# An mLSTM attention and two dense layers on one core: another order of the work ahead of the first product, with maxima spread by transfers and weight slices issued by ACT's queue

## The edit

- The rows of maxima of tiles 0 to 2 come as those of the other tiles do: they are written to DRAM and read back for all partitions (`load_m`, 512 KB a tile). `spread_m`, `pick_m` and their matmuls are gone.
- PE does the scores of tiles 0 to 2 first, with the transposes of the chain of maxima between them, then the products with the values; the state updates of tiles 2 and 3 move into steps 1 and 3 (`FIRST_STATES`), and the tiles of block 1 start at steps 1, 6 and 11 instead of 0, 5 and 10. A tile is finished one step sooner, and behind the step's low part `glo` and weight split.
- The ring has 6 slots for 4, the splits run 6 slices ahead for 4 (`EARLY`), and the low input-weight parts of slices 0 to 5 are made by POOL, not by DVE. Tiles 2 and 3 have buffers of their own for k, v and o.
- The 16 weight slices of the first layer are issued by ACT's queue, between its operations, and no longer by SP's. ACT also adds the 1 of the output gate, which was DVE's.

The diff without declarations, renamed buffers and helpers that only look up a buffer:

```diff
 NEG = -1.0e30
 GR = 5
 LAG = 3
-RING = 4
+RING = 6
+EARLY = 6
+POOL_LO = 6
+FROM_ACT = 11
+BEHIND = 1
+FIRST_STATES = {1: 2, 3: 3}
 SPARE = 6
 X2_STEPS = (7, 9, 11)
...
-    return NF * (g // T - 1) + 5 * (g % T) - (g >= 2 * T)
+    if g < 2 * T:
+        return (1, 6, 11)[g - T]
+    return NF * (g // T - 1) + 5 * (g % T) - 1
...
+        kvo_first = {2: x2_flat[:, at:at + KVO], 3: x2_flat[:, at + KVO:at + 2 * KVO]}
...
+        def load_w(eng, n):
+            slot, loaded, _ = raw_w(n)
+            if n == RING - 3:
+                wait(eng, "s_ps", 4)
+            before = n - RING if n < NF else n - SPARE if n >= NF + SPARE else -1
+            if before >= 0:
+                win_lo_done(eng, before)
+                wait(eng, "wout_lo", before + 1)
+            eng.dma_start(slot, w_all[n // NF, n % NF]).then_inc(loaded, 16)
...
             sp.dma_start(ends[:, 0:2, :], gates_ends).then_inc(s["ends_in"], 16)
-            sp.dma_start(o_of(0), kvo[0, :, DM + H * E:KVO].rearrange("t (h d) -> t h d", d=D)).then_inc(s["o_in_0"], 16)
             load_qk(0)
             sp.dma_start(inner[:, 0:2, :], gates_inner).then_inc(s["inner_in"], 16)
-            sp.dma_start(kvo_t[0][:, 0:DM + H * E], kvo[0, :, 0:DM + H * E]).then_inc(kvo_in[0], 16)
-            load_qk(1)
-            load_kvo(1)
+            sp.dma_start(o_of(0), kvo[0, :, DM + H * E:KVO].rearrange("t (h d) -> t h d", d=D)).then_inc(s["o_in_0"], 16)
             wait(sp, "m_ready", 1)
             sp.dma_start(m_dram[0], ends[0:R, 3, :]).then_inc(s["m_stored"], 16)
+            load_qk(1)
+            load_m(0)
             load_qk(2)
-            for n in range(RING):
-                load_w(n)
+            load_m(1)
+            sp.dma_start(kvo_t[0][:, 0:DM + H * E], kvo[0, :, 0:DM + H * E]).then_inc(kvo_in[0], 16)
+            load_m(2)
+            load_kvo(1)
             load_kvo(2)
             load_qk(3)
+            load_kvo(3)
             load_m(3)
             wait(sp, "m_all_ready", 2)
             sp.dma_start(m_dram[1:CH - 1].rearrange("c r t -> (c r) t"), inner[:, 3, :]).then_inc(s["m_rest_stored"], 16)
             sp.dma_start(m_dram[CH - 1], ends[R:2 * R, 3, :]).then_inc(s["m_rest_stored"], 16)
-            load_kvo(3)
+            load_m(4)
             load_qk(4)
-            load_m(4)
...
             for t in range((BLOCKS - 1) * NF):
-                if t + RING < NF:
-                    load_w(t + RING)
...
+            def keep_last(g):
+                pool.wait_ge(s["masked"], g + 1)
+                nc.gpsimd.tensor_copy(last[:, g, :].unsqueeze(2), wts[g % 3][:, :, P - 1:P]).then_inc(s["last_ready"], 1)
...
+            def split_lo(n):
+                slot = raw_w(n)[0]
+                pool.wait_ge(s["win_hi"], n + 1)
+                whole = slot[:, 0:2 * P].rearrange("p (k n) -> p k n", n=P)
+                nc.gpsimd.tensor_tensor(win[:, n, 3:5, :], whole, f32(win[:, n, 0:2, :]), ALU.subtract).then_inc(s["win_lo_first"], 1)
+                pool.wait_ge(s["win_lo_first"], 2 * n + 1)
+                nc.gpsimd.tensor_tensor(win[REM:P, n, 2, :], slot[REM:P, 2 * P:3 * P], f32(win[REM:P, n, 2, :]), ALU.subtract)\
+                    .then_inc(s["win_lo_first"], 1)
+                pool.wait_ge(s["win_lo_first"], 2 * n + 2)
...
-            mask(1)
-            split_out_lo(0)
-            mask(2)
-            make_wv(1)
-            split_out_lo(1)
+            for g in range(T):
+                mask(g)
+                keep_last(g)
+                if g == 0:
+                    make_wv(0)
+            for n in range(EARLY):
+                if n == 4:
+                    make_wv(1)
+                    mask(T)
+                    keep_last(T)
+                if n < POOL_LO:
+                    split_lo(n)
+                split_out_lo(n)
             make_wv(2)
-            split_out_lo(2)
-            split_out_lo(3)
-            mask(3)
-            make_wv(3)
...
+                        if t == 2:
+                            make_wv(T)
...
+                if g != 2:
+                    wait(act, "x_ready", g - 1)
+                nc.scalar.activation(gate_of(g)[:], o_of(g), ACT.Exp, scale=-1.0).then_inc(s["egate_ready"], 1)
+                act.wait_ge(s["egate_ready"], g + 1)
+                nc.scalar.activation(gate_of(g)[:], gate_of(g)[:], ACT.Copy, bias=1.0).then_inc(s["gplus_ready"], 1)
...
                 if u == 0:
+                    m_loaded(act, g)
                     act.wait_ge(s["a_col_ready"], 1 if c in (0, CH - 1) else 2)
-                if g == 2:
-                    act.wait_ge(s["m_ps"], 4)
...
-                    m = m_banks(g)[u][:, (h - u * HH) * P:(h - u * HH + 1) * P] if g < T else w[:, h, :]
-                    nc.scalar.activation(w[:, h, :], m, ACT.Exp, bias=a_col[:, c, r:r + 1], scale=-1.0).then_inc(s["exp_ready"], 1)
+                    nc.scalar.activation(w[:, h, :], w[:, h, :], ACT.Exp, bias=a_col[:, c, r:r + 1], scale=-1.0).then_inc(s["exp_ready"], 1)
...
+            out_gate(0)
+            act.wait_ge(s["a_ps"], 2)
+            nc.scalar.activation(a_col[:, 1:CH - 1, :].rearrange("p c r -> p (c r)"), A2[:, 0:P], ACT.Copy).then_inc(s["a_col_ready"], 1)
+            for n in range(RING - 3):
+                load_w(act, n)
             exponents(0, 0)
-            out_gate(0)
             exponents(0, 1)
             exponents(1, 0)
             exponents(1, 1)
-            out_gate(1)
-            exponents(2, 0)
-            exponents(2, 1)
-            split_hi(0)
-            split_out_hi(0)
-            first_state(0)
+            for n in range(RING - 3, RING):
+                load_w(act, n)
             act.wait_ge(s["d_ready"], 1)
             nc.scalar.activation(inner[:, 2, :], inner[:, 2, :], ACT.Exp)
             nc.scalar.activation(ends[:, 2, :], ends[:, 2, :], ACT.Exp).then_inc(s["int_exp"], 1)
-            x_hi(0, 0, 0, acc[2])
+            exponents(2, 0)
+            exponents(2, 1)
+            out_gate(1)
             out_gate(2)
-            split_hi(1)
-            split_out_hi(1)
+            for n in range(2):
+                split_hi(n)
+                split_out_hi(n)
+            x_hi(0, 0, 0, A0)
+            for n in range(2, 4):
+                split_hi(n)
+                split_out_hi(n)
+            x_hi(1, 0, 1, A0)
+            first_state(0)
+            for n in range(RING, RING + 3):
+                load_w(act, n)
+            exponents(3, 0)
+            x_hi(2, 0, 2, A0)
+            exponents(3, 1)
             first_state(1)
-            x_hi(1, 0, 1, acc[2])
-            split_hi(2)
-            split_out_hi(2)
-            x_hi(2, 0, 2, acc[2])
-            first_state(2)
-            split_hi(3)
-            split_out_hi(3)
+            for n in range(4, EARLY):
+                split_hi(n)
+                split_out_hi(n)
+            for n in range(RING + 3, RING + 5):
+                load_w(act, n)
             out_gate(3)
-            exponents(3, 0)
-            exponents(3, 1)
...
+                        if t + EARLY < NF:
+                            split_hi(t + EARLY)
+                            split_out_hi(t + EARLY)
+                        if FROM_ACT <= t + RING + EARLY - BEHIND < NF:
+                            load_w(act, t + RING + EARLY - BEHIND)
...
             summed(inner, every)
-            gate_plus(0)
-            gate_recip(0)
             highest(inner, every)
-            weigh(0)
-            gate_plus(1)
-            gate_recip(1)
-            weigh(1)
             dve.wait_ge(s["last_ps"], 1)
...
-            weigh(2)
+            gate_recip(0)
             dve.wait_ge(s["m0_ps"], 1)
...
+            weigh(0)
+            weigh(1)
+            finish(0)
+            weigh(2)
+            gate_recip(1)
             finish(1)
-            x_lo(0, 0, 0, acc[2])
-            gate_plus(2)
+            x_lo(0, 0, 0, A0)
             gate_recip(2)
-            dve.wait_ge(s["a_ps"], 2)
-            nc.vector.tensor_copy(a_col[:, 1:CH - 1, :].rearrange("p c r -> p (c r)"), acc[1][:, 0:P]).then_inc(s["a_col_ready"], 1)
-            split_lo(0)
             finish(2)
-            x_lo(1, 0, 1, acc[2])
-            split_lo(1)
-            x_lo(2, 0, 2, acc[2])
-            split_lo(2)
+            x_lo(1, 0, 1, A0)
+            x_lo(2, 0, 2, A0)
             dve.wait_ge(s["int_ps"], 1)
-            nc.vector.tensor_copy(int_col[:, 1:CH - 1, :].rearrange("p c r -> p (c r)"), A1[:, 0:P])
-            nc.vector.tensor_copy(int_col[:, CH - 1, :], A1[:, P + R:P + 2 * R]).then_inc(s["int_ready"], 1)
-            nc.vector.tensor_copy(decay[:, 1:CH - 1, :].rearrange("d c r -> d (c r)"), A1[0:D, 2 * P:3 * P]).then_inc(s["decay_ready"], 1)
-            split_lo(3)
...
+            for n in range(POOL_LO, EARLY):
+                split_lo(n)
...
-                            gate_plus(g)
                             gate_recip(g)
...
-                        g = tile_at(t, 4)
```

(95 more changed lines are left out.)

180 lines of the change are left out of this document (75 added, 105 removed).

## What the kernel has to compute

```python
for t in range(S):                                   # mLSTM, m starts at -1e30
    m_new = np.maximum(f_gate[:, :, t] + m, i_gate[:, :, t])
    f_stab = np.exp(f_gate[:, :, t] + m - m_new)
    i_stab = np.exp(i_gate[:, :, t] - m_new)
    m = m_new
    C = f_stab[..., None, None] * C + i_stab[..., None, None] * np.einsum('bhd,bhe->bhde', vt, kt)
    n = f_stab[..., None] * n + i_stab[..., None] * kt
    h_tilde = np.einsum('bhde,bhe->bhd', C, qt)
    denom = np.maximum(np.abs(np.einsum('bhd,bhd->bh', n, qt)[..., None]), 1.0)
    y[:, :, t] = h_tilde / denom / (1.0 + np.exp(-o_gate[:, :, t]))
h = x @ moe_w_in                                     # first dense layer, x: 3072 x 320
x = np.maximum(h, 0.0) ** 2 @ moe_w_out
h = x @ moe2_w_in                                    # second dense layer
out = np.where(h > 0.0, h, np.exp(np.minimum(h, 0.0)) - 1.0) @ moe2_w_out
```

## Baseline

| what | value |
|---|---|
| time, median of 3 runs | 877.79 us (877.78 to 878.11) |
| the profiled execution | 878.74 us, span 877.0 us |
| busy: PE, DVE, ACT, POOL | 98%, 59%, 50%, 43% of the span |
| first product of step 0 starts | 50.73 us |
| PE busy in 50 to 70, 70 to 90, 90 to 110, 110 to 130 us | 17.73, 14.79, 16.49, 19.33 us |
| PE busy in 200 to 300 us | 100.00 us |

### Profiler output for the unedited kernel

The page is one execution under the profiler, slowest core; times in us unless marked ns, Lnnn a source line. Parts: engine busy times, 40 slices in busy tenths (PEclk is TensorE's granted clock), DMA queues, the critical chain, the costliest instruction groups (busy, mean ns, idle before and its releaser), DMA issues.

```text
span 877.0 us, 15290 instructions
## 1 busy us (share of the span) xinstructions
PE 858.6 (98%) x5633; PEld 838.5 (96%) x5633; DVE 514.6 (59%) x879; ACT 436.7 (50%) x955; POOL 379.0 (43%) x409
## 2 busy tenths in 40 slices
PE   9996899999999999999999999999999999999998
PEld 7876899999999999999999999999999999999998
DVE  4478888777678587775763764444444444444443
ACT  2274566465565565655734654434444443434343
POOL 2155564454444444543532754333334343433333
PEclk9997999999999999999999999999999999999999
DMA  6265443335354333453402410000000000000000
GB/s 166 82 213 178 133 104 100 99 104 135 90 162 108 101 99 100 108 135 102 130 4 96 117 50 1 16 10 13 11 2 23 1 23 1 24 1 23 1 24 24
DMA packets 21487, 63.86 MB, mean 73 GB/s; under 512 B 3012, under 2 KB 8996, under 8 KB 18852
## 3 DMA queue, kind: packets, MB, share of 16 engines
q1 hardware_dynamic: 21412, 62.88, 25.7%
HBM read 55.61 MB, written 4.03 MB: 68 GB/s over the span
## 4 chain that ended last, share of the span: by engine, by line
PE 91%; DVE 5%; DMA 1%; issue 1%; ACT 1%; POOL 1%; SPq 0%; DVEq 0%; ACTq 0%; POOLq 0%
PE hps L932 39%; PE acc L946 37%; PE att L849 4%; PE att L798 2%; PE att L841 2%; PE att L832 1%; PE att L854 1%; DMA x<-in_w_all 1%; PE acc L819 1%; DVE win L652 1%; PE hps L877 1%; PE att L855 1%; DVE win L651 1%; PE hps L798 0%; PE acc L807 0%
## 5 line engine op out<-in xcount | busy, mean ns | idle before, releaser
L932 PE MATMUL hps<-xth,win 128*128 128x384 f32 x1280 | 351.5, 340 | 2.2 <-DVE xtl L644 1.2
L946 PE MATMUL acc<-wout,ghi 128*128 128x320 f32 x1536 | 348.5, 313 | 0.0
L932 PE MATMUL hps<-xtl,win 128*128 128x384 f32 x768 | 260.2, 339 | 0.0
L946 PEld LDWEIGHTS acc<-wout,ghi 128*128 128x128 f32 x1536 | 259.0, 189 | 0.3 <-POOL glo L377 0.3
L946 PE MATMUL acc<-wout,glo 128*128 128x320 f32 x768 | 238.2, 310 | 0.0
L932 PEld LDWEIGHTS hps<-xth,win 128*128 128x128 f32 x1280 | 230.4, 189 | 3.0 <-DVE xtl L644 1.6
L377 POOL TENSOR_TENSOR glo<-hact,ghi 128x384 fp32r<-128x384 f32 x128 | 130.0, 1016 | 218.6 <-ACT ghi L544 218.6
L370 POOL TENSOR_TENSOR hact<-hact 128x384 f32<-128x384 f32 x128 | 109.5, 855 | 182.1 <-ACT hact L499 180.1
L748 DVE TENSOR_TENSOR glo<-hact,ghi 128x384 fp32r<-128x384 f32 x128 | 81.3, 635 | 116.1 <-POOL hact L370 115.8
L499 ACT ACTIVATE hact<-hps 128x384 f32<-128x384 f32 x128 | 62.7, 490 | 169.9 <-PE hps L932 169.9
L932 PEld LDWEIGHTS hps<-xtl,win 128*128 128x128 f32 x768 | 145.2, 189 | 0.0
(11 more groups left out here) (151 smaller groups left out, 736.3 us busy)
## 6 DMA issues: line engine op xcount, KB each, us to landing
raw<-in_qk SPq DMA_DIRECT2D x20, 960.0 KB, 7.1
kvo<-in_kvo SPq DMA_DIRECT2D x23, 484.0 KB, 7.8
wts<-m_rows SPq DMA_DIRECT2D x21, 512.0 KB, 4.8
x<-in_w_all SPq DMA_DIRECT2D x16, 352.0 KB, 6.4
wts<-in_w_all SPq DMA_DIRECT2D x12, 352.0 KB, 3.0
out_x<-hsum SPq DMA_DIRECT2D x16, 160.0 KB, 1.9
state_rows<-state SPq DMA_DIRECT2D x40, 52.5 KB
kvo<-in_w_all SPq DMA_DIRECT2D x4, 352.0 KB, 4.4
```

The source lines that it names most:

```text
L932: last = nc.tensor.matmul(hps[t % 2][:, 0:NT], win[:, j, w, :], x[:, kk, :], start=(i == 0), stop=(i == len(parts) - 1))
L946: last = nc.tensor.matmul(acc[u][:, 0:DM], g[t % GR][:, cols], wout[:, j, w, :], start=(j == 0 and i == 0), stop=(j == NF - 1 and i == 2))
```

## On the chip

Run time went down by 1.4%.

| kernel | median | executions | ratio to before | first product | profiled execution |
|---|---|---|---|---|---|
| before | 877.95 us | 877.78 to 878.78 | | 50.73 us | 878.74 us, span 877.0 us |
| changed | 866.44 us | 862.01, 865.41, 867.48, 869.71 | 0.9864 (0.9818 to 0.9910) | 36.56 us | 862.01 us, span 860.3 us |

The change made the kernel 11.5 us faster by the medians. The profiled execution is the fastest of the four, so what it shows of gaps is the mild case.

What follows compares the result with a forecast made beforehand. PE was taken to set the end, with work of fixed length from the first product on and lacking work only in block 0. The terms 12 + 9 - 3 = 18 us gave 860 us, range 851 to 870 us.

Steps and rivals of the forecast that it cites:

- The start: Ahead of the dense layers: PE's first product moves from 50.73 us to 38 to 39 us, 12 us sooner.
- PE's work ahead of the first product: Three scores of 3.78 us, three value products of 3.64, some 6 us of transposes and one state update: about 28 us.
- 5 or 6 us of new waits: On PE ahead of the first product: for the maxima from DRAM and the late gates of tiles 1 and 2.
- The two late reciprocals: Two reciprocals of 2.15 us left on DVE's chain by the gates of tiles 1 and 2, late on ACT.
- 9 us of gaps and low clock: Block 0: larger ring on its own queue and lighter DVE take away perhaps 9 us of PE's idle time and low clock.
- 3 us of new waiting: Block 0: POOL makes six more splits of about 2 us each ahead of step 0's square, charged with 3 us.
- a ring of 6 on a queue of its own: Block 0: with lighter DVE, removes perhaps 9 us; PE waited 10.2 us for tiles behind splits, which waited 17.8 for slices.
- The range: Whole kernel: 851 to 870 us around 860 us, with 0.93 for faster, 0.03 for the same, 0.04 for slower.

## Review

### Why the prediction was right in direction and range, and too large in size

**The main cause.** The kernel became faster, 877.95 to 866.44 us, because PE starts the first product of the dense layers at 36.6 to 37.4 us instead of 50.73 us. Behind it nothing was gained on balance: from the first product to the end it was 826.3 us before and 823.7 and 827.7 us in two profiles of the changed kernel. The forecast was a gain of 2.0%; 1.4% was measured (0.9 to 1.8%).

**The start, forecast 12 us sooner, was 14.2 and 13.4 us sooner.** The prediction added up PE's work ahead of the first product, about 28 us, and 5 or 6 us of new waits. The work is 28 us in the trace. The start times of the rows of the two kernels give where the 14.2 us come from: the spreading matmuls 11.1 us, fewer warming matmuls 2.2, one state update that moved behind the first product 1.25, and 1.3 for a set of scores that happened to run at the higher level of the clock (in the second profile it did not), less 1.7 us of additional waits. The waits are 3.8 us in all, and not for what the prediction named: 2.1 us for queries and keys still on their way, 1.6 us for DVE's finishes, and none for the maxima themselves. The two late reciprocals do lie on DVE's chain, but with both left out the first product came at 37.29 us, held by POOL's weighted values.

The missing matmuls alone did not do it. With the maxima by transfer and the old order kept, the first product moved by 2.9 us, and the total was 878.34 us beside 878.65 us. PE stood 6.92 us for tile 0's weights, since the store of the maxima took 7.29 us behind other loads and a reciprocal stood ahead of the weights on DVE, and 8.1 of the 11.1 us came back as waits. The new order keeps PE fed: it puts that store ahead of the loads of k and v of tile 0 and all of tile 1's (2.49 us), and scores and the chain of maxima ahead of the products with the values. The order alone cannot have done it either, since PE stood only 2.1 us ahead of the first product in the kernel before. Which part of the order matters most was not told apart.

**Block 0 was forecast to give back 9 us of gaps and low clock for 3 us of new waiting, 6 us on balance; it gave 2.5 us in one profile and took 1.5 us in the other. This term was too large.** The prediction said that PE's waits for finished tiles came from splits waiting for weight slices (17.8 us of ACT's waiting), and that a ring of 6 on a queue of its own would remove them. These waits of PE fell from 10.9 us to 5.0 and 7.9 us, and POOL's new one took 2.8 and 3.0 us of that. No low clock was gained that shows: without its gaps the stretch is 815.4 us before and 815.9 and 816.8 us after, with the moved state update of 0.8 us in it.

- The slices were late, but it mattered little. In the kernel before with the slices merely issued by ACT, those 17.8 us were gone from the list of waits, PE still waited 8.9 us for finished tiles instead of 10.2 us, and the total was 878.04 us beside 880.63 us, a ratio whose interval contains 1. Putting the slices back on SP's queue in the changed kernel moved the median by 0.5 us. The ring of 6 was not tried alone.
- What sets the longest gap is DVE together with POOL. In the 10 us around that gap DVE was busy for 9.8 us in the kernel before and for 9.7 and 9.5 us in two profiles of the changed kernel, a part of it in instructions that POOL's work drew out. Edits that took a wait from PE moved it to another place: the values of tile 2 sooner (867.5 us), the transposes a step later (867.4 us), four edits at once, of slice queue, tile 2's values, DVE's order and spare matmuls in PE's waits (863.9 us, still 4.8 us of waiting for tile 3). That DVE's load paces the whole of block 0 is argued from this and not shown: over 50 to 70 us DVE had 1.3 us of idle time in one profile and 2.8 us in the slower one, its own longest waits are for POOL's squares (9.6 us in 50 to 120 us), and no run took work off DVE in this block.
- The two engines hinder each other. DVE's slice split took 0.42 us alone and 3.56 us beside POOL's low parts of the queries. With those cut to a quarter it took 1.47 us, and PE's gap for the tile behind it was 2.28 us instead of 4.25 us, though the total did not move clear of the spread.

**The new waiting on POOL, forecast 3 us, was 2.8 to 3.0 us.** The engine and the size are right and the place is near: the forecast had POOL's square of step 0's product come late, and PE stood at the state update of tile 2 ahead of step 2, for values that POOL made right before that square. That the sizes agree is partly luck, since the six added splits took 1.2 to 1.3 us each and not about 2. Yet the move to POOL that causes the wait seems to pay: with the six low parts back on DVE the kernel took 870.2 us and the first product came at 40.58 us. The wait has a second price that the forecast left out: behind it steps 2 and 3 ran at the lower level of the clock and took 5.4 us; with the wait filled by spare matmuls they took 3.3 us. Even so the total with all waits filled, 863.94 us, is the same share of the kernel before as the changed kernel's, 0.983 and 0.984.

**The range** held because it had room for block 0 at nothing. The forecast of 18 us is 12 us at the start, which was 1 to 2 us too small, and 6 us behind it, of which little or nothing came; part of the one error hid the other. In the second profile the sum closes: 13.4 us at the start, less 1.5 us behind it, is 11.9 us, beside 11.5 us by the medians.

**The spread between executions** is not explained. The changed kernel's executions lay 7.7 us apart, and 3.9 us when it was timed again; those of the kernel before lay 1.0 us apart at first and 4.6, 4.9 and 2.5 us later. So it is not shown that the spread came with the change.

### What to carry to other kernels

A list of waits tells who stood, not what it cost: before an engine's wait for data is counted as gain, look at the engine that the bottleneck waits for, and whether it had any idle time of its own in that stretch. Taking instructions off the bottleneck is worth only what the order of the other engines and transfers can feed: here 11.1 us of matmuls went, and in the old order 8.1 us came back as waits, a small store behind large loads at their head. Two steps that suggest themselves and were not tried here: take work off the engine that has no idle time ahead of the gap, and keep two engines that hinder each other from running their long operations at the same time.

### What the runs showed of the hardware that was not expected

- **DVE stands for POOL's instruction, and for several in a row.** DVE's split of 128x256 f32 took 0.42 us alone, 1.50 us beside POOL's operations on 40x512 f32 in one profile, and 3.56 us in another. There it began 0.4 us behind the start of two such operations (2.87 us together), a square of 0.82 us followed them at once, and the split ended 0.3 us behind the square. The Trainium skill, page "SBUF — State Buffer", section "SBUF: two separate sides", says that the port pair shared by the two engines is an exclusive lock held for a whole instruction, with the loser fully blocked; it names DVE operations with two inputs in SBUF, as the split is, among those that take it. The trace agrees with the blocking; that DVE did not get its turn between POOL's instructions is not in that sentence and is shown by the 3.56 us.
- **Moving the victim does not save it.** With the finish put ahead of the split, the finish's product took 2.73 us for its usual 0.49 us.
- **The granted clock of a profile can be wrong for a whole stretch.** The kernel before and its variant with ACT's queue run the same value products, at 3.64 and 3.63 us for 16, in 10 to 36 us; the windows of the two give these clocks, in this order (busy us of PE, PE's weight loads, DVE, ACT and POOL, granted clock, DMA share, GB/s):

```profile
10.00:36.00 26.00, 26.00 (x100) 19.06 (x99) 8.91 (x15) 6.64 (x22) 5.55 (x6) 1.00 0.39 117
```

```profile
10.00:36.00 26.00, 26.00 (x99) 18.95 (x99) 10.45 (x26) 6.14 (x20) 4.78 (x6) 0.50 0.41 124
```

  The same products take 1.87 us later on, at 55.68 us of the changed kernel. So PE was at the lower level, 1.2 GHz, in both, and the 1.00 of the first is wrong: durations of a known shape are the better witness. All 14 profiles show the same: in three the opening matmuls ran at the higher level and then fell, and the profile gives 0.50 behind them; in the eleven others the opening was already at the lower level (3.78 us for 16 small matmuls), and the profile gives 1.00 for all of 0 to 36 us. The Trainium skill, page "TensorE: Matmul & The Clock Gate", section "Seeing it yourself", warns that such records have been seen to be unreliable; the pair above agrees.
- **The level after the same opening differs from one execution to the next.** Behind the same eight warming matmuls the first 16 score matmuls of the changed kernel took 2.45 us in one profile and 3.78 us in the next. In the kernel before the first set of spreading matmuls took 3.78 us, in its variant with ACT's queue 2.05 us, and that first product came 2.8 us sooner with PE's opening otherwise unchanged. So part of any difference in the start between two single profiles, up to 2.8 us here, can be the level alone.
